# Unused matmul passes in TensorE's rests at the start of a fused attention and expert kernel

## The diff under test

A helper issues n matmuls of a 128x128 table of ones with itself into a bank of PSUM whose content is not read afterwards. It is called in five places: 16 passes as soon as the table is there, 6 behind the scores of chunk 0, 40 behind the last rank pass, 14 once all rows are stored (TensorE waits for that store here, which it did not before), and 9 behind the transposes of tile 0.

```diff
--- before.py
+++ after.py
@@ -58,6 +58,7 @@
     GT = 4 * P
     NG = NT * P // GT
     SAFE_DECAY = 0.8
+    START_PASSES, FIRST_PASSES, SORT_PASSES, LOAD_PASSES, SPLIT_PASSES = 16, 6, 40, 14, 9
     UF = 4
     NQ = F2T // UF
     BY_DVE = UF // 2
@@ -1051,6 +1052,10 @@
                 with act.Fori(0, B) as n:
                     exps(redo_route, n, NC, upto[NC][:, :, NC])
 
+        def idle_passes(bank, n):
+            for _ in range(n):
+                nc.tensor.matmul(bank[:, 0:P], ones[:], ones[:], start=True, stop=True)
+
         def attend_pe(pe):
             for s in tile_sems.values():
                 pe.sem_inc(s, LEAD)
@@ -1131,12 +1136,15 @@
                 nc.tensor.matmul(ps_gate[:, RANK_AT + cols:RANK_AT + 2 * cols], ones[:], flat, start=True, stop=True
                                  ).then_inc(ranked_, 1)
 
+            pe.wait_ge(pool_consts, 3)
+            idle_passes(ps_y, START_PASSES)
             pe.wait_ge(pool_consts, 5)
             pe.wait_ge(k_grown, POW - 1)
             for q in range(PAIRS):
                 mm = nc.tensor.transpose(ps_xT[:, q * P:(q + 1) * P], k_pow[:, q, :], ident[:])
             mm.then_inc(pow_turned, 1)
             scores(0, 0)
+            idle_passes(ps_y, FIRST_PASSES)
             pe.wait_ge(pow_ready, 1)
             pe.wait_ge(wide_ready, 1)
             def batch(b, first, last):
@@ -1171,6 +1179,9 @@
             gate(B - 1, NC - 1)
             pe.wait_ge(logits_ready, done(NT - 1))
             rank(main_route, B, LAST[1])
+            idle_passes(ps_y, SORT_PASSES)
+            pe.wait_ge(x_stored, 16 * NT)
+            idle_passes(ps_y, LOAD_PASSES)
             redoing = unsafe(pe)
 
             def one_step(a, t, i):
@@ -1717,6 +1728,7 @@
                     mm.then_inc(y_half[h], 1)
 
                 turn_tile(0, 0)
+                idle_passes(ps_out2[1], SPLIT_PASSES)
                 with pe.Fori(0, E // 2 - 1) as m:
                     for par in range(2):
                         t = m * 2 + par
```

## The computation

```python
for t in range(S):                                   # attention, state (B, H, D, D)
    cur = np.einsum('bhd,bhe->bhde', u[None] * kt, vt)
    y[:, :, t] = np.einsum('bhd,bhde->bhe', rt, state + cur)
    state = w[None, :, :, None] * state + np.einsum('bhd,bhe->bhde', kt, vt)
...
do_compute = x @ w_skip > 0                          # experts, top 1
e_idx = np.argmax(xc @ w_gate, axis=1)
h = np.maximum(xc[mask] @ w1[e], 0.0)
y[mask] = gate_w[mask, None] * (h @ w2[e])
out[do_compute] = xc + y
...
h = x @ w_in                                         # dense
sp = np.where(h > 20.0, h, np.log1p(np.exp(np.minimum(h, 20.0))))
return (h * np.tanh(sp)) @ w_out
```

## Baseline

| | |
|---|---|
| median of 3 runs | 755.48 us |
| profiled execution, its time / its span | 757.99 us / 756.1 us |
| TensorE matmul busy | 700.2 us (93%) |
| VectorE / ScalarE / GpSimd busy | 519.0 / 479.1 / 195.9 us |
| chain that ended last | TensorE 80%, VectorE 8%, ScalarE 3%, DMA 2% |
| mean granted TensorE clock | 0.966 |

### Its profile

How to read it: one execution, slowest core, us unless ns; L and a number is a source line. 1 busy time by engine, 2 the same in 40 slices (tenths; PEclk the granted TensorE clock), 3 DMA queues, 4 the chain that set the end, 5 groups by cost and what they waited for, 6 DMA issues and landing times.

```text
span 756.1 us, 11977 instructions
## 1 busy us (share of the span) xinstructions
PE 700.2 (93%) x4424; PEld 653.6 (86%) x4424; DVE 519.0 (69%) x603; ACT 479.1 (63%) x776; POOL 195.9 (26%) x173
## 2 busy tenths in 40 slices
PE   4999999936999999899699999999999999999994
PEld 4999999836999999788589999999999999999984
DVE  6778897755766666626676667777766767777672
ACT  3778788922666666335755766676666667666572
POOL 6455777740133332600000300030021003001202
PEclk9899999976999999999989999999999999999998
DMA  8958978323777776210010001011000101000001
GB/s 284 315 201 287 348 270 288 126 74 127 248 255 276 268 277 227 69 50 0 1 43 0 32 11 42 0 42 42 0 14 28 42 0 42 0 1 12 31 1 42
DMA packets 36814, 83.41 MB, mean 110 GB/s; under 512 B 4074, under 2 KB 19580, under 8 KB 36770
## 3 DMA queue, kind: packets, MB, share of 16 engines
q1 hardware_dynamic: 31728, 70.85, 27.5%
q0 software_dynamic: 4096, 11.77, 4.1%
q10 hardware_dynamic: 946, 0.21, 0.2%
HBM read 67.89 MB, written 15.79 MB: 111 GB/s over the span
## 4 chain that ended last, share of the span: by engine, by line
PE 80%; DVE 8%; issue 4%; ACT 3%; DMA 2%; POOL 1%; POOLq 0%; ACTq 0%; DVEq 0%; SPq 0%
PE ps_h L1760 8%; PE ps_h L1762 8%; PE ps_h L1761 8%; PE ps_y L1103 4%; PE ps_out L1778 4%; PE ps_out L1776 4%; PE ps_out L1777 4%; PE ps_att L1067 3%; PE ps_out L1714 3%; PE ps_h L1699 3%; PE ps_out L1715 3%; PE ps_out L1716 3%; PE ps_h L1701 3%; PE ps_h L1700 3%; PE ps_y L1088 2%
## 5 line engine op out<-in xcount | busy, mean ns | idle before, releaser
L1375 POOL DMA_INDIRECT out_rows<-res,ids x24 | 41.0, 1707 | 380.0 <-ACT res L1452 333.3
L1469 ACT ACTIVATE h<-ps_h 128x512 f32<-128x512 f32 x96 | 56.5, 599 | 118.5 <-PE ps_h L1762 86.4
L1760 PE MATMUL ps_h<-x_hi,both_hi 128*128 128x512 f32 x288 | 113.3, 393 | 3.2 <-ACT h L1469 3.2
L1762 PE MATMUL ps_h<-x_hi,both_lo 128*128 128x512 f32 x288 | 112.9, 392 | 0.0
L1761 PE MATMUL ps_h<-x_lo,both_hi 128*128 128x512 f32 x288 | 112.7, 391 | 0.0
L1653 DVE SCALAR_TENSOR_TENSOR n<-e 128x2048 f32<-128x2048 f32 x24 | 55.0, 2292 | 45.6 <-ACT e L1473 45.6
L1649 DVE TENSOR_SCALAR e<-h 128x2048 f32<-128x2048 f32 x24 | 29.5, 1228 | 71.6 <-ACT h L1469 71.6
L1760 PEld LDWEIGHTS ps_h<-x_hi,both_hi 128*128 128x128 f32 x288 | 54.5, 189 | 14.4 <-issue 3.9
L1762 PEld LDWEIGHTS ps_h<-x_hi,both_lo 128*128 128x128 f32 x288 | 54.5, 189 | 12.0
L1761 PEld LDWEIGHTS ps_h<-x_lo,both_hi 128*128 128x128 f32 x288 | 54.4, 189 | 10.7
L1699 PE MATMUL ps_h<-xe_hi,w_hi 128*128 128x256 f32 x192 | 55.1, 287 | 2.1 <-DVE xe_lo L1504 2.1
(11 more groups left out here) (215 smaller groups left out, 1883.4 us busy)
## 6 DMA issues: line engine op xcount, KB each, us to landing
turned_in<-in_turned_rk SPq DMA_DIRECT2D x24, 512.0 KB, 5.3
w_raw<-in_moe_w SPq DMA_DIRECT2D x8, 1536.0 KB, 9.0
w_in<-in_moe_w SPq DMA_DIRECT2D x8, 1536.0 KB
rk_in<-in_rows_rk SPq DMA_DIRECT2D x24, 384.0 KB, 4.7
v_in<-in_rows_v SPq DMA_DIRECT2D x24, 256.0 KB, 5.2
both_raw<-in_w_pieces SPq DMA_DIRECT2D x8, 768.0 KB, 4.9
x<-sorted_rows SPq DMA_DIRECT2D x6, 772.0 KB, 4.4
sorted_rows<-y_tok SPq DMA_DIRECT2D x8, 386.0 KB, 6.9
```

Of the source, the lines that this page charges most:

```text
L1469: nc.scalar.activation(h2[:, q % 2, f, :], ps_h2[f][:], ACT.Copy).then_inc(h2_ready[f], 1)
L1760: nc.tensor.matmul(ps_h2[f][:], win_hi[:, j, cols], x2_hi[:, j, :], start=(j == 0), stop=False)
L1762: mm = nc.tensor.matmul(ps_h2[f][:], win_lo[:, j, cols], x2_hi[:, j, :], start=False, stop=(j == KT - 1))
```

## A guess before measuring

TensorE was taken to bound the chunks from chunk 3 on, VectorE's splits tile 0's downward product. 755.5 less 2.7 (start) and 0.5 (tile 0) gave 752.3 us, range 749.0 to 755.8 us.

## Measured

The kernel now needs 0.80% more time.

The changed kernel took 760.72 us in the median of nine runs (758.3 to 764.9), against 755.48 us before: 5.2 us more, ratio 1.0080 with a 95% interval of 1.0063 to 1.0097. Forecast were 752.3 us, and 755.8 at most.

What follows compares the result with a forecast made beforehand.

Steps and rivals of the forecast that it cites:

- the price of the jump: Behind the load passes, before tile 0: flag check and jump, 1.04 us of issue on VectorE, might now show on TensorE.
- 0.5 us of gain for tile 0: At tile 0: faster transposes, set against flag check and jump, were taken to save 0.5 us.
- at most 0.8 us won by faster transposes: At tile 0: transposes end at most 0.8 us earlier if 1.76 us of them shrink to about 1.0.
- The strongest rival: Start and load: start gives nothing, passes plus jump overrun the load by about 1.5 us, 757 us; no chance of its own.
- the slower side: Whole kernel: slower by over 0.5%, chance 0.08.
- the start: Around chunk 0: a TensorE already fast at 19.7 us would give 3.1 us, of which 2.7 us were taken.
- each chunk waits for TensorE: From chunk 3 on: TensorE hardly rests, so what is won at the start, 2.7 us, reaches the end.
- 0.4 us, and for late rows only: At the start: 2.7 us taken of the 3.1, since chunk 3's rows may arrive last amid dense transfers.
- The strongest rival's other condition: Before chunk 2: the clock falls again in the rests up to 19.7 us, so the start gives nothing; no separate chance.
- VectorE, not TensorE, decides when the downward product can go on: At tile 0: VectorE splits hidden blocks until 192.30 us and the downward product waits, though faster upward matmuls save about 2 us.

## Review

### Why the prediction was wrong

**The main cause.** The change makes TensorE wait until all rows are stored before it reads the flag and jumps over the redo block. Before, it read and jumped right behind the last rank pass, in a wait of 14.5 us; now the flag read and the jump, with a load of instructions, lie between the stores and tile 0, on the path that sets the end. In the changed kernel it showed as 3.76 us of issue, 3.34 of them after the sorted rows had landed, and the first transposes came 3.1 us later. Without that wait and its 14 passes the kernel took 757.04 us in place of 760.72; with those two alone it took 762.14 us, against 755.35 before; with the wait alone, without any pass, 758.75 us against 755.53; with the jump put ahead of the passes and the wait (25 passes in place of 40 behind the rank pass) it took 754.29 us. So wait and jump cost by themselves, 3.2 us, and passes between them hold the jump back further. The Trainium skill, in "Runtime: NRT & Kernel Launch", section "Instruction fetch mechanics", says that a taken branch beyond what the sequencer holds forces a DMA fetch before execution goes on; the trace agrees, with one instruction load at 175.2 to 175.6 us and the transposes at 177.73. How the 3.76 us divide into flag read, load and jump is not shown.

**The step that failed: the price of the jump.** The prediction saw that the flag and the jump might now show, but priced them by VectorE's row, 1.04 us of issue at the same check, and set 0.5 us of gain for tile 0. (Its own figures, at most 0.8 us won by faster transposes and 1.04 us for the jump, give a loss of 0.2 us; it gives no reason for the 0.5.) On TensorE the same step took 3.76 us here, 4.37 us with the wait and its 14 passes alone, 4.47 us where the jump stood ahead of the passes, and 5.9 us behind the bare wait: at least 3.6 times as much. An instruction load fell into each of these; in the changed kernel's trace none fell into VectorE's 1.04 us. The strongest rival had named an overrun of the load by passes and jump, but at 1.5 us; it was 3.34. The step's price could not be read in the trace of before, since the engine's only idle time there was put down to the transfer that ended it; that alone was reason to give the term a wide bound and the slower side a bigger chance than 0.08.

**The second step that failed: the start.** The prediction took 2.7 us, from 8.95 us for a chunk at the low speed against 5.86 us for the next, and held that what is won there reaches the end because each chunk waits for TensorE. The lead came: chunk 3 began at 26.17 us against 28.59. It did not stay: at the last gate matmuls 0.3 us were left, and with the passes of the start alone the kernel took 756.08 us, ratio 1.0019 (1.0000 to 1.0037). What failed is that every chunk waits for TensorE: once TensorE is early, chunks wait for something else. In the changed kernel 1.6 us of the lead were there until chunk 21, and 1.3 of them went in that chunk, where TensorE waited 0.60 and 0.43 us for VectorE and before had not waited. In the run with the passes of the start alone the lead was 4.1 us at chunk 3. Two chunks took 6.41 and 7.52 us, as GpSimd waited 4.49 us for rows and TensorE for GpSimd, with the loads filling 94.8% of the DMA engines' time; the rest went later, the last of it at chunk 21. The prediction took off 0.4 us, and for late rows only.

The strongest rival's other condition, that the clock falls again in the rests up to 19.7 us so that the start gives nothing, came true in part: in the changed kernel the granted clock was 0.50 from 20 to 22 us, and with the passes of the start alone it was 1.00, which goes with the leads of 2.4 and 4.1 us. So the fall made the lead smaller, but it is not what took the lead away.

**What was right.** At tile 0 VectorE, not TensorE, decides when the downward product can go on: with the passes ahead of the upward product alone, that product ran at full speed, and VectorE's last split still came 17.7 us after the first transpose, as before (ratio 1.0003, 0.9977 to 1.0028). In the changed kernel that split came 3.1 us later, just as the transposes did, and the downward product waited 0.42 us for a split where before it had rested nowhere. The at most 0.8 us for faster transposes was the right size, but not reached: after the rest of 3.76 us the four transposes of the first bank took 1.08 us against 1.12 before, with a granted clock of 0.59 from 178 to 184 us. With the jump ahead of the passes they took 0.66 us, the clock was 1.00 from 172 to 184 us, and the last split came 17.0 us after the first transpose, 0.7 us won. In the time this and all other passes together gave nothing that can be told from noise (ratio 0.9991, 0.9974 to 1.0009).

**What stays open.** Without the wait and the load passes 1.7 us remain over before (1.0020, 1.0003 to 1.0037). The passes of the start may hold 0.7 us of them; the rest is within the spread and was not taken apart. Whether the lead of the start is lost at the same places in every execution is open as well: in the trace with the jump ahead of the passes, the fastest of its twelve executions, 2.1 us of it were left at the last gate matmuls, and without any pass at the start these also came up to 1.5 us earlier than in the trace of before. Why one VectorE step at chunk 21 took 1.07 us in place of 0.21 was not followed up.

### What to carry to other kernels

A wait put ahead of a branch moves the branch too: look at what the engine's sequencer did for free in the idle time that you fill, and put flag reads and jumps ahead of the filling. The price of a step that was hidden in a long wait can be in no row of that engine, and here another engine's row was no bound for it. A lead that one engine wins early reaches the end only if nothing else limits a later stage: follow the other engines and the loads through all the chunks behind, and ask which would be waited for first, before counting it.

### What the runs showed of the hardware

- Check of the same flag and jump over the redo block: 1.04 us of issue on VectorE, with no instruction load in that time in the changed kernel's trace; 3.8 to 4.5 us on TensorE behind matmuls and 5.9 us behind a bare wait, with one load of the same queue each time, 2.5 us or more ahead of the next matmul.
- The first passes began at 4.05 us, behind 4.05 us of issue, though GpSimd had the three tables that they wait for ready at 1.18 us; what filled that time is not shown. They ran until about 10 us and held the transposes of the decay table from 7.66 to 9.96 us, without harm to the end of chunk 1.
- Passes were fast where no long rest lay ahead: 14 took 3.39 us when a rest of 0.42 us parted them from 40 others, and 5.43 us after a rest of 10.87 us; 9, with six transposes ahead of them, took 2.17 us where the rest before those was 0.27 us and 4.01 us where it was 3.76 us. The Trainium skill, in "TensorE: Matmul & The Clock Gate", Part 1, has the array's clock depend on how busy it has been recently; these rows agree.
- The attention's length varies between executions by more than the change is worth: the last gate matmuls began between 154.82 and 162.17 us in the traces.
